# Attention over pairs of heads: one head's queries and keys in the upper 64 rows, the other's in the lower 64

## The edit

A step still makes four score tiles, but of two heads: the heads 2m and 2m + 1 form a pair, head 2m in rows 0 to 63 and head 2m + 1 in rows 64 to 127, for keys and queries alike. The keys are no longer held twice. Step 2m makes tiles 0 and 1 of both heads, step 2m + 1 tiles 2 and 3. Keys and queries are transposed, copied and split once for a pair, at full width (448 columns), in alternate steps. The two groups of a step's scores (one tile of both heads each) stand apart in PE's order, with the transposes of probability tile 1 and half of the values between them. The values run two steps behind the scores and the outputs three. There are six raw buffers for queries and keys where there were four, four of pT_hi and pT_lo where there were two, the squares of the first six heads are summed without folding where it was the first two, and x_tok holds 12 heads where it held 48, with each store waiting for the one before.

```diff
-        q_n = [sb(f"q_n{u}", [R, T, D]) for u in range(2)]
+        q_n = [sb(f"q_n{u}", [R, T, 2, D]) for u in range(2)]
         k_nn = [sb(f"k_nn{u}", [R, T, 2, D]) for u in range(2)]
         v_hl = [sb(f"v_hl{u}", [R, T, 2, D], F32R) for u in range(2)]
         kT_hi = [sb(f"kT_hi{u}", [P, S], F32R) for u in range(2)]
         kT_lo = [sb(f"kT_lo{u}", [P, S], F32R) for u in range(2)]
-        qT_hi = [sb(f"qT_hi{u}", [P, S // 2], F32R) for u in range(2)]
-        qT_lo = [sb(f"qT_lo{u}", [P, S // 2], F32R) for u in range(2)]
-        neg_max = [sb(f"neg_max{u}", [R, T]) for u in range(2)]
-        sums = [sb(f"sums{u}", [R, T]) for u in range(2)]
+        qT_hi = [sb(f"qT_hi{u}", [P, S], F32R) for u in range(2)]
+        qT_lo = [sb(f"qT_lo{u}", [P, S], F32R) for u in range(2)]
...
-        probs = sb("probs", [R, T, S])
-        pT_hi = [sb(f"pT_hi{u}", [R, T, S], F32R) for u in range(2)]
-        pT_lo = [sb(f"pT_lo{u}", [R, T, S], F32R) for u in range(2)]
+        probs = sb("probs", [R, 4, S])
+        pT_hi = [sb(f"pT_hi{w}", [R, T, S], F32R) for w in range(4)]
+        pT_lo = [sb(f"pT_lo{w}", [R, T, S], F32R) for w in range(4)]
...
+            def norm_k(m):
+                pool.wait_ge(s_r, 2 * m + 2)
+                if m > 1:
+                    pool.wait_ge(s_trk, m - 1)
                 for a in range(2):
-                    last = pool.tensor_tensor(k_nn[u][:, :, a, :], qk_raw[n % 4][:, 1, :, :], factors(u, 1), ALU.mult)
+                    n = 2 * m + a
+                    last = pool.tensor_tensor(k_nn[m % 2][:, :, a, :], qk_raw[n % RAW][:, 1, :, :], factors(n, 1), ALU.mult)
                 last.then_inc(s_kn, 1)
 
-            def norm_q(n, u):
-                pool.wait_ge(s_r, n + 1)
-                if n < EARLY:
-                    pool.wait_ge(s_kn, n + 1)
-                if n > 1:
-                    pool.wait_ge(s_trq, n - 1)
-                pool.tensor_tensor(q_n[u][:, :, :], qk_raw[n % 4][:, 0, :, :], factors(u, 0), ALU.mult).then_inc(s_qn, 1)
+            def norm_q(m):
+                pool.wait_ge(s_r, 2 * m + 2)
+                if m > 1:
+                    pool.wait_ge(s_trq, m - 1)
+                for a in range(2):
+                    n = 2 * m + a
+                    last = pool.tensor_tensor(q_n[m % 2][:, :, a, :], qk_raw[n % RAW][:, 0, :, :], factors(n, 0), ALU.mult)
+                last.then_inc(s_qn, 1)
...
+            def scores(s, parts=(0, 1)):
+
+                m, u = s // 2, s // 2 % 2
+                for j in parts:
+                    if s > 0:
+                        pe.wait_ge(s_exp, 4 * (s - 1) + 2 * j + 2)
+                    if j == 0 and s % 2 == 0:
+                        pe.wait_ge(s_qlo, m + 1)
+                    t = 2 * (s % 2) + j
+                    for i, (qT, kT) in enumerate(((qT_hi, kT_hi), (qT_hi, kT_lo), (qT_lo, kT_hi))):
+                        for a in range(2):
+                            rows = slice(a * D, (a + 1) * D)
+                            last = pe.matmul(ps_s[0:R, 2 * j + a, 0:S], qT[u][rows, t * R:(t + 1) * R], kT[u][rows, :], start=i == 0, stop=i == 2)
+                    last.then_inc(s_s, 2)
...
+            keep_running(pe, 44, ps_pt[:, 0, 0:P], ident)
+            transpose_k(0)
+            transpose_q(0, ps_ux)
+            keep_running(pe, 12, ps_pt[:, 0, 0:P], ident)
+            scores(0)
+            keep_running(pe, 4, ps_pt[:, 0, 0:P], ident)
+            for s in range(N):
+                if s == 0:
+                    transpose_emb()
+                if s % 2 == 1 and (s + 3) // 2 < N // 2:
+                    transpose_k((s + 3) // 2)
+                if s % 2 == 0 and 0 < s // 2 + 1 < N // 2 and s > 0:
+                    transpose_q(s // 2 + 1, ps_tr)
+                transpose_p(s, 0)
+                if s >= 3:
+                    outputs(s - 3)
+                if s + 1 < N:
+                    scores(s + 1, (0,))
+                transpose_p(s, 1)
+                if s == 0:
+                    transpose_k(1)
+                if s >= 2:
+                    values(s - 2, 0)
+                if s + 1 < N:
+                    scores(s + 1, (1,))
+                transpose_p(s, 2)
+                transpose_p(s, 3)
+                if s == 0:
+                    transpose_q(1, ps_tr)
+                if s >= 2:
+                    values(s - 2, 1)
+            outputs(N - 3)
+            for n in (N - 2, N - 1):
+                values(n, 0)
+                values(n, 1)
+            outputs(N - 2)
+            keep_running(pe, 4, ps_s[:, 3, 0:P], ident)
+            outputs(N - 1)
+            keep_running(pe, 14, ps_s[:, 3, 0:P], ident)
...
+            square(0, 0)
+            square(1, 1)
+            square_emb()
+            square(2, 0)
+            square(3, 1)
+            copy_k(0)
+            copy_q(0, ps_ux)
+            square(4, 0)
+            square(5, 1)
+            for s in range(N):
+                exp(s, 0)
+                if s >= 3:
+                    copy_u(s - 3)
+                for i in range(1, 4):
+                    exp(s, i)
+                split_hi(s, 0)
+                split_hi(s, 1)
+                if s == 0:
+                    copy_k(1)
+                    square(6, 0)
+                elif s % 2 == 1 and (s + 3) // 2 < N // 2:
+                    copy_k((s + 3) // 2)
+                elif s % 2 == 0 and s // 2 + 1 < N // 2:
+                    copy_q(s // 2 + 1, ps_tr)
+                if s + 7 < N:
+                    square(s + 7, (s + 1) % 2)
+                split_hi(s, 2)
+                split_hi(s, 3)
+                if s == 0:
+                    copy_q(1, ps_tr)
+            for n in range(N - 3, N):
+                copy_u(n)
...
+            for s in range(N):
+                row_max(s, 1)
+                if s > 0:
+                    split_lo(s - 1, 3)
+                if s >= 3:
+                    store_x(s - 3)
+                    batch_logits(s - 3)
+                if s == 0:
+                    sum_squares(4, 0)
+                    sum_squares(5, 1)
+                if s == 1:
+                    place_emb()
+                if s + 6 < N:
+                    sum_squares(s + 6, s % 2)
+                if s >= 2:
+                    invert_sums(s - 2)
+                if s + 1 < N:
+                    row_max(s + 1, 0)
+                split_lo(s, 0)
+                split_lo(s, 1)
+                if s == 0:
+                    split_k(1)
+                elif s % 2 == 1 and (s + 3) // 2 < N // 2:
+                    split_k((s + 3) // 2)
+                elif s % 2 == 0 and s // 2 + 1 < N // 2:
+                    split_q(s // 2 + 1, ps_tr)
+                split_lo(s, 2)
+                if s == 0:
+                    split_q(1, ps_tr)
+            split_lo(N - 1, 3)
+            for n in range(N - 3, N):
+                store_x(n)
+                batch_logits(n)
+                if n + 1 < N:
+                    invert_sums(n + 1)
...
-            with nc.sbuf_tensor("x_tok", [R, T, B * H, D + E], F32, side="right") as x_tok:
+            with nc.sbuf_tensor("x_tok", [R, T, H, D + E], F32, side="right") as x_tok:
```

More of the change, by code:

```diff
@@ L41, in sem @@
             return ctx.enter_context(nc.semaphore(name))
-        qk_raw = [sb(f"qk_raw{w}", [R, 2, T, D]) for w in range(4)]
+        qk_raw = [sb(f"qk_raw{w}", [R, 2, T, D]) for w in range(RAW)]
         v_raw = [sb(f"v_raw{u}", [R, T, D]) for u in range(2)]
@@ L48, in attention @@
         meansq = [sb(f"meansq{u}", [R, 2 * T]) for u in range(2)]
-        rstd = [sb(f"rstd{u}", [R, 2 * T]) for u in range(2)]
+        rstd = [sb(f"rstd{w}", [R, 2 * T]) for w in range(4)]
         minus_half = sb("minus_half", [R, 2 * T])
@@ L57, in attention @@
         kT_lo = [sb(f"kT_lo{u}", [P, S], F32R) for u in range(2)]
-        qT_hi = [sb(f"qT_hi{u}", [P, S // 2], F32R) for u in range(2)]
-        qT_lo = [sb(f"qT_lo{u}", [P, S // 2], F32R) for u in range(2)]
-        neg_max = [sb(f"neg_max{u}", [R, T]) for u in range(2)]
-        sums = [sb(f"sums{u}", [R, T]) for u in range(2)]
+        qT_hi = [sb(f"qT_hi{u}", [P, S], F32R) for u in range(2)]
+        qT_lo = [sb(f"qT_lo{u}", [P, S], F32R) for u in range(2)]
+        neg_max = [sb(f"neg_max{u}", [R, 4]) for u in range(2)]
+        sums = [sb(f"sums{w}", [R, T]) for w in range(4)]
         sums_eps = [sb(f"sums_eps{u}", [R, T]) for u in range(2)]
@@ L84, in attention @@
         s_gain_in, s_gain, s_made = sem("s_gain_in"), sem("s_gain"), sem("s_made")
-        s_qk_in = [sem(f"s_qk_in{w}") for w in range(4)]
+        s_qk_in = [sem(f"s_qk_in{w}") for w in range(RAW)]
         s_v_in = [sem(f"s_v_in{u}") for u in range(2)]
@@ L95, in attention @@
         s_u, s_uc, s_x, s_xc, s_se, s_rs = (sem(x) for x in ("s_u", "s_uc", "s_x", "s_xc", "s_se", "s_rs"))
[L96 to L97 removed]
+        s_emb, s_estep, s_en, s_te, s_mix = (sem(x) for x in ("s_emb", "s_estep", "s_en", "s_te", "s_mix"))
         def load_gains(engine, half):
```

(221 more changed lines are left out.)

221 lines of the change are left out of this document (54 added, 167 removed).

## What the kernel has to compute

```python
# q, k, v: batch 4, heads 12, seq 448, head_dim 64; x for the experts: 1792 x 768; E = 8, F = 1024; last layers 768 -> 2048 -> 768
def rmsnorm(x, g):
    rms = np.sqrt(np.mean(x * x, axis=-1, keepdims=True) + 1e-06)
    return x / rms * g
q_n, k_n = (rmsnorm(q, g_q), rmsnorm(k, g_k))
scores = scale * np.matmul(q_n, k_n.transpose(0, 1, 3, 2))
scores = scores - np.max(scores, axis=-1, keepdims=True)
attn = np.exp(scores)
attn = attn / (np.sum(attn, axis=-1, keepdims=True) + 1e-09)
return np.matmul(attn, v).astype(np.float32)
...
x = np.ascontiguousarray(attn_out.transpose(0, 2, 1, 3)).reshape(B * S, H * D)
x = _moe_ref(x=x, **moe_kwargs)      # expert_idx = argmax(xn @ en.T / tau); relu(x @ w1[e]) @ w2[e], weighted
return _moe2_ref(x=x, **moe2_kwargs)  # h = x @ w_in; max(0.01 h, h) @ w_out
```

## Where the time went without the edit

| what | value |
|---|---|
| time, median of 3 runs (lowest to highest) | 1185.02 us (1183.91 to 1186.14) |
| span of the profiled execution | 1183.9 us |
| PE, DVE, ACT, POOL busy over the span | 99%, 83%, 69%, 48% |
| PE, DVE, ACT, POOL busy from 180 to 220 us | 40.00, 37.64, 38.39, 34.65 us of 40 |
| granted clock of TensorE in all stretches read | 1.00 |
| start of the last values and outputs of the attention | 325.10 and 326.78 us |

### One profiled run, no edit

One profiled execution on the slowest core, in us unless ns is written; L12 is line 12 of the kernel. 1 busy time (PEld: TensorE's weight loads), 2 busy tenths in 40 slices (PEclk: granted clock), 3 DMA queues, 4 the chain that ended last, 5 costly groups with the idle time before them and its releaser, 6 DMA issues. The chain is left out here.

```text
span 1183.9 us, 22379 instructions
## 1 busy us (share of the span) xinstructions
PE 1174.1 (99%) x7163; PEld 1059.1 (89%) x7163; DVE 978.2 (83%) x1380; ACT 821.1 (69%) x1574; POOL 569.1 (48%) x635
## 2 busy tenths in 40 slices
PE   9999999999999999999999999999999999999998
PEld 7888888878788998999989989899999999999997
DVE  6999999999789999999999998888534887883353
ACT  6999999999766877877778777655434754433343
POOL 7998888888334667666777762311101010000010
PEclk9999999999999999999999999999999999999999
DMA  2244333322123743764465105444237532203353
GB/s 75 62 138 120 107 101 107 90 76 60 32 63 119 256 161 135 267 257 144 161 225 176 55 14 187 118 138 121 74 100 231 172 105 67 81 27 86 114 165 105
DMA packets 101314, 144.83 MB, mean 122 GB/s; under 512 B 32136, under 2 KB 72840, under 8 KB 101200
## 3 DMA queue, kind: packets, MB, share of 16 engines
q1 hardware_dynamic: 94880, 112.96, 31.0%
q0 software_dynamic: 6160, 30.44, 7.8%
q10 hardware_dynamic: 160, 0.00, 0.0%
HBM read 205.83 MB, written 19.34 MB: 190 GB/s over the span
## 5 line engine op out<-in xcount | busy, mean ns | idle before, releaser
L996 ACT CAST w_hi<-w_raw 128x768 fp32r<-128x768 f32 (+1 forms) x294 | 249.7, 930 | 17.4 <-DMA w_raw<-moe_w_in 9.9
L1231 DVE TENSOR_TENSOR w_lo<-w_raw,w_hi 128x1024 fp32r<-128x1024 f32 x85 | 185.4, 2216 | 1.3 <-ACT w_hi L996 1.2
L811 POOL TENSOR_TENSOR w_lo<-w_raw,w_hi 128x1024 fp32r<-128x1024 f32 x41 | 103.0, 2515 | 101.0 <-ACT w_hi L996 101.0
L1239 DVE TENSOR_TENSOR w_lo<-w_raw,w_hi 128x768 fp32r<-128x768 f32 x127 | 134.3, 1119 | 0.0
L1759 POOL DMA_INDIRECT out_rows<-o_sb,out_index x4 | 4.1, 1013 | 266.2 <-DVE y_sb L2108 203.5
L436 ACT ACTIVATE probs<-ps_s,neg_max 112x448 f32<-112x448 f32 x192 | 123.1, 652 | 0.0
L506 DVE TENSOR_REDUCE neg_max<-ps_s 112x2 f32<-112x896 f32 x96 | 104.1, 1085 | 20.5 <-PE ps_s L298 20.4
L936 PE MATMUL ps_y<-w_hi,hT_hi 128*128 128x384 f32 x336 | 116.9, 348 | 0.0
L512 DVE TENSOR_TENSOR pT_lo<-ps_pt,pT_hi 112x448 fp32r<-112x448 f32 x192 | 113.6, 611 | 1.5 <-ACT pT_hi L445 1.3
L937 PE MATMUL ps_y<-w_lo,hT_hi 128*128 128x384 f32 x336 | 113.2, 337 | 0.0
L938 PE MATMUL ps_y<-w_hi,hT_lo 128*128 128x384 f32 x336 | 113.1, 337 | 0.0
(11 more groups left out here) (391 smaller groups left out, 3433.9 us busy)
## 6 DMA issues: line engine op xcount, KB each, us to landing
w_raw<-moe_w_in SPq DMA_DIRECT2D x80, 1536.0 KB
out_raw<-moe_w_out_in SPq DMA_DIRECT2D x63, 384.0 KB, 3.1
in_raw<-moe_w_in_in SPq DMA_DIRECT2D x16, 384.0 KB
raw_odd<-moe_w_in_in SPq DMA_DIRECT2D x16, 384.0 KB
qk_raw<-q_in SPq DMA_DIRECT2D x48, 112.0 KB, 2.0
qk_raw<-k_in SPq DMA_DIRECT2D x48, 112.0 KB, 2.2
v_raw<-v_in SPq DMA_DIRECT2D x48, 112.0 KB, 2.0
x_rows<-x_tok SPq DMA_DIRECT2D x48, 112.0 KB, 2.6
```

The lines of the kernel that those rows point to most:

```text
L811: pool.tensor_tensor(w1_lo[:, c, :], w1_raw[:, c, :], w1_hi[:, c, :].bitcast(F32), ALU.subtract).then_inc(s_w1plo, 1)
L996: act.copy(out[:, c, :], raw[:, c, :]).then_inc(s_hi, 1)
L1231: dve.tensor_tensor(w1_lo[:, c, :], w1_raw[:, c, :], w1_hi[:, c, :].bitcast(F32), ALU.subtract).then_inc(s_w1lo, 1)
L1239: dve.tensor_tensor(w2_lo[:, c, :], w2_raw[:, c, :], w2_hi[:, c, :].bitcast(F32), ALU.subtract).then_inc(s_w2lo, 1)
```

## Expected

The prediction took PE, busy for all of 40 us, as the bound before and after the change. From 1185.0 us it took off 48 x 0.2 = 9.6 us and added 2 us for start and end: 1177.4 us, range 1170 to 1187.

## On the chip

Slower: a run takes 1.6% more time than it did.

The changed kernel takes 1203.63 us (median of 4 runs, 1203.45 to 1205.13) against 1185.45 us for the kernel before: a ratio of 1.0157, with an interval of 1.0143 to 1.0172. It is 18 us slower.

What follows compares the result with a forecast made beforehand.

Steps and rivals of the forecast that it cites:

- PE sets the pace of the kernel before: Attention before the change: PE, busy for all of 40 us, sets the 6.40 us per head; ACT 38.4, DVE 37.6.
- No engine is fuller than it was, so PE stays the bound: Attention step: work falls on PE, ACT (0.45 us less per head) and DVE (0.4 us less), so PE still bounds.
- 0.27 us of PE time saved per head: Key and query transposes: two PE transposes fewer per head, at 136 ns busy time each, save about 0.27 us.
- The 0.2 us taken as saved: Each attention step of 6.40 us: 0.2 us saved after a deduction for the new order, 9.6 us over 48.
- The chain through the last split and the next exponential: Step's end: ScalarE's last split stands between PE's last transpose and the next exponential; part of PE's gain subtracted.
- a part of 0.07 us: Attention step: deduction from PE's 0.27 us gain for more matmul-kind changes and ScalarE's last split, leaving 0.2 us.
- The way to the other side, a step of 6.6 us and 1196 us: Chain from last transpose back to PE exceeds 6.4 us; step 6.6, total about 1196 us; slower's chance 0.16.
- the 9.6 us it gave for 48 steps: Attention steps in the slower case: a step of 6.6 us adds 9.6 us to 1185 us.
- 2 us for start and end: Two heads normed before the first scores, and two heads' values kept for last, cost 2 us together.
- What a step saves or loses reaches the end: After the attention: PE is full there too, so a step's saving should reach the end, 48 times over.

## Review

### Why the prediction was wrong

The prediction was 1177.4 us in a range of 1170 to 1187 us, and faster at 0.76. The kernel takes 1203.63 us and is slower. The main cause is a loop of waits between TensorE and ScalarE that the new order makes: a step can't be shorter than PE's way from the first probability transpose of a step to the last two, plus ScalarE's two splits of these and its exponential for the next step, since the next first transpose waits for that. This sums to 6.6 us, against 6.39 us that PE's plain work took in a step before. With a square of 0.64 us put into the loop, and no work added, the kernel took 1228.2 us (7.11 us a step); with one matmul of 0.20 us moved out of it, 1198.3 us (6.44 us a step).

Point by point:

- **PE sets the pace of the kernel before: right.** With two transposes per head left out of the old order, and nothing else changed, a step went from 6.39 to 6.20 us and the kernel to 1177.4 us.
- **No engine is fuller than it was, so PE stays the bound: wrong, and this is the step that failed.** All engines did become less busy (PE 39.1, ACT 35.0, DVE 35.0 us of 40). But that no engine has more to do bounds a step only where each one can work without waiting. With two transposes fewer in each step of the changed kernel as well, it took 1203.2 us, nothing less. The whole saving on PE goes into a wait.
- **0.27 us of PE time saved per head: too large.** It was read from busy time over count (136 ns for one of the four key transposes). By the starts of the groups, four take 0.38 us. The two query transposes between the values took 0.12 us, and the value matmul behind them another 0.07 to 0.09 us more than in a row: in the old order the values took 2.01 us with the two transposes among them and 1.82 us in a late head without. That makes 0.19 us for the two and 0.57 with the keys, now 0.38. But the values are still cut in two, now by scores, and take 1.89 us, and from the start of the output group to that of the scores it is 0.93 us instead of 0.85. So the new order without any wait is some 6.34 us, only 0.05 us under the old one. The 0.2 us taken as saved could not have come even without the loop.
- **The chain through the last split and the next exponential: named, and taken as too cheap.** The prediction had seen that PE has only half of the values and four transposes to do beside it, and subtracted a part of 0.07 us for that and for the changes between kinds of matmuls. Adding the parts shows it: in the changed kernel's trace the 0.63 us until the first split, 0.86 us for the two and 0.79 us for the exponential and its way to PE come to 2.28 us, while PE's work beside them (eight transposes in 0.75 us, values in 0.90, four transposes in 0.38) comes to 2.03 us. The difference is the wait of 0.25 us.
- **The way to the other side, a step of 6.6 us and 1196 us: right in the step, short in the time.** Its chain went on over the next scores, the row maximum and the low split. The loop that sets the step closes earlier, at the first transpose that waits for the exponential; the path over row maximum and low split would hold a step at 6.44 us, by the trace of the kernel with one matmul moved out of the loop. Against the 9.6 us it gave for 48 steps, the slower plain step cost 8.0 us over 41 steps; two more losses come from the other steps. The sum of a batch's logits on VectorE (0.81 us), hidden before, now costs 0.59 us three times. The last steps before the end, where the kernel before ran faster (6.0 and 5.3 us for its last two) because transposes and then scores had run out, keep their 6.6 us: 2.1 us, with waits of 0.47 us for the exponential in the trace.
- **2 us for start and end: too small.** The start gave 1.0 us and the end 4.9 us, together 5.9. The start hides two things: the first probability transposes came 5.4 us earlier (15.34 us against 20.71), and 4.35 us of standing PE behind VectorE, which waited for the folded squares of head 6, took this back. With the sum of these squares made later the fourth step began 4.2 us earlier than in the kernel before, and the kernel took 1199.4 us. Of the 4.9 us of the end 1.0 lies behind the last outputs; how the rest splits between values of two heads kept for last and the waits there was not tried.
- **What a step saves or loses reaches the end: right.** The experts' first matmul is 17.9 us later and the span 17.8 us longer.

That an engine is held by the instruction ahead of it is what makes the loop. In the timeline of the changed kernel the splits of tiles 2 and 3 run from 210.93 us, and the exponential of the next step follows at 211.79, though its scores and row maximum had been ready since 209.4. The Trainium skill says the same in "PSUM — Partial Sum Buffer", section "Engine vs sequencer instructions": the queues of ScalarE, VectorE and GpSimd are strictly first in, first out, and matmuls keep program order. The trace agrees.

With one matmul moved out of the loop and the sum of squares of head 6 made later, the kernel took 1194.0 us (ratio 1.0079), so 9 us remain over the kernel before (6.6 us by the two profiled spans). By its trace the fourth step begins 4.1 us earlier than in the kernel before, the 44 steps to the last are 6.1 us longer in all (0.04 us in a plain step, the three batch sums, the last steps), and from the last step to the experts it is 4.6 us longer; no run took these apart. Nor was the change tested in pieces: that its other parts, such as fewer places in x_tok and stores in order, cost nothing in a step rests on the waits in the trace, none of which names a store.

### What to carry to other kernels

When engines hand work to each other in a loop of steps, the fullest engine gives only the least that a step can take: add up each closed path from an instruction in one step to the same in the next, with the programs' order as edges, and compare the longest with the fullest engine. Work counts only by where it stands: 0.2 us of matmul moved from inside the loop to beside it was worth more than two transposes left out, which were worth nothing. Price a removed instruction by the distance between the starts of its group and the next, and by what the next then gains or loses, not by its busy time.

### What the runs showed of the hardware

- Transposes in a row cost far less than their records: one lasts 258 to 265 ns, four in a group take 0.37 to 0.43 us from start to start, and two between values 0.12 us, with 0.07 to 0.09 us more for the value matmul behind them. Two left out of a group of four key transposes gave 0.19 us.
- In the changed kernel PE did nothing from 18.5 to 22.9 us, and the granted clock fell from 1.00 to 0.50: it was 1.00 from 19 to 20 us, 0.55 from 20 to 21, and stayed at 0.50 until 30 us, though PE was busy for all of 28 to 30 us; from 30 to 31 us it was 0.83, and 1.00 from 31 to 32. Of the two levels 0.50 is 1.2 GHz instead of 2.4. The Trainium skill, "TensorE: Matmul & The Clock Gate", section "What's actually happening", has the throttled state as the default, released by activity. The fall after a gap in the work, and the rise with PE busy again, agree. With the gap cut from 4.35 us to pieces of 0.2 and 1.6 us the clock fell as well, 0.75 from 22 to 24 us and 0.50 from 24 to 26, which was not expected.
